# Attention outputs computed with time on rows and turned by three transposes, in place of nine partial copies

### What does this kernel compute?

```python
for t in range(S):                       # S = 768, D = 48, B = 4, H = 8
    state = alpha[:, :, t, :, None] * state + einsum('bhd,bhe->bhde', k[:, :, t], v[:, :, t])
    y[:, :, t] = einsum('bhd,bhde->bhe', q[:, :, t], state)
x = y.transpose(0, 2, 1, 3).reshape(B, S, H * D)
# network 1: mixes x with its predecessor in time, then
r * (relu(xk @ w_k) ** 2 @ w_v)          # r = sigmoid(xr @ w_r)
# network 2: h = relu(x2 @ w_in); (h * sigmoid(conv3(h))) @ w_out
```

### What was edited?

For each pair, the stationary operand of the output products is now the queries or the scores and the moving one is the state (96 columns) or one head's values (48 columns), so that y comes out with time on rows. It needs no `vpad`. ScalarE copies y to SBUF once (`y_copy`). A new step A3, placed one tile of the network after A2 where there is one, transposes three 128x128 blocks into `ps_update` (`turned`) and ScalarE copies them into `xT` at once (`xT_copy`). A3 waits until VectorE has read the state update from `ps_update`; the next chunk's update waits until `xT_copy` has read the bank. GpSimd's wait for the excess check, which went with `vpad`, is kept through a semaphore `raw_free`. In `ORDER` the tile V3 moves ahead of X6 to X8, and V0 stands between A2 and A3 of chunk 2. Left out of the diff below: renamed openings of semaphores, declarations, the lists' unchanged parts and the dropped table of pieces.

```diff
@@ -20,15 +20,17 @@
 
 
 ORDER = ([("R", t) for t in range(6)]
-         + [("A1", 0), ("K", 0), ("K", 1), ("A2", 0), ("K", 2), ("K", 3), ("A1", 1), ("K", 4), ("K", 5),
-            ("A2", 1), ("K", 6), ("A1", 2), ("K", 7), ("A2", 2), ("V", 0), ("X", 0), ("X", 1), ("A1", 3),
-            ("V", 1), ("X", 2), ("A2", 3), ("V", 2), ("X", 3), ("K", 8), ("X", 4), ("K", 9), ("X", 5), ("A1", 4),
-            ("K", 10), ("K", 11), ("A2", 4), ("K", 12), ("K", 13), ("A1", 5), ("K", 14), ("K", 15), ("A2", 5), ("X", 6), ("X", 7), ("X", 8), ("V", 3), ("X", 9),
+         + [("A1", 0), ("K", 0), ("K", 1), ("A2", 0), ("K", 2), ("A3", 0), ("K", 3), ("A1", 1), ("K", 4), ("K", 5),
+            ("A2", 1), ("K", 6), ("A3", 1), ("A1", 2), ("K", 7), ("A2", 2), ("V", 0), ("A3", 2), ("X", 0), ("X", 1),
+            ("A1", 3), ("V", 1), ("X", 2), ("A2", 3), ("V", 2), ("A3", 3), ("X", 3), ("K", 8), ("X", 4), ("K", 9),
+            ("X", 5), ("A1", 4), ("K", 10), ("K", 11), ("A2", 4), ("K", 12), ("A3", 4), ("K", 13), ("A1", 5),
+            ("K", 14), ("K", 15), ("A2", 5), ("V", 3), ("A3", 5), ("X", 6), ("X", 7), ("X", 8), ("X", 9),
             ("V", 4), ("X", 10), ("V", 5), ("X", 11)])
-ATTENTION = ("A1", "A2", "X")
-
-FIRST_ORDER = ([(kind, c) for c in range(NC - 2) for kind in ("A1", "A2")]
-               + [("A1", 4), ("X", 0), ("X", 1), ("X", 2), ("A2", 4), ("A1", 5), ("X", 3), ("X", 4), ("X", 5), ("A2", 5)]
+ATTENTION = ("A1", "A2", "A3", "X")
+
+FIRST_ORDER = ([(kind, c) for c in range(NC - 2) for kind in ("A1", "A2", "A3")]
+               + [("A1", 4), ("X", 0), ("X", 1), ("X", 2), ("A2", 4), ("A3", 4), ("A1", 5), ("X", 3), ("X", 4),
+                  ("X", 5), ("A2", 5), ("A3", 5)]
                + [("X", m) for m in range(6, 12)])
 
 TILES = [step for step in ORDER if step[0] not in ATTENTION]
@@ -305,7 +308,8 @@
 
 
                     hold(sp, kd_done, b, NC, c - 1)
-                    hold(sp, vpad_done, b, NC, c - 1)
+                    hold(sp, qd_done, b, NC, c - 1)
+                    hold(sp, raw_free, b, NC, c - 1)
                     for a in range(2):
                         sp.dma_start(raw[i][64 * a:64 * a + D, :, :, :], qka[b, c, a]).then_inc(raw_in[i], 16)
                     hold(sp, y_done, b, NC, c - 1)
@@ -384,9 +388,7 @@
                     nc.gpsimd.affine_select(out=ident[:, :], in_=ident[:, :], compare_op=ALU.not_equal, fill=1.0,
                                             base=0, pattern=[[-1, P]], channel_multiplier=1).then_inc(consts, 1)
                     for s in state:
-                        nc.gpsimd.memset(s[:, :, :], 0.0)
-                    for t in vpad:
-                        last = nc.gpsimd.memset(t[:, :, :, :], 0.0)
+                        last = nc.gpsimd.memset(s[:, :, :], 0.0)
                     last.then_inc(consts, 1)
                 for s, per in ((mix_lo, NX - len(DVE_LOWS)), (sq_lo, 16)):
                     pool.sem_inc(s, per)
@@ -403,16 +405,12 @@
                 def queries(b, c):
                     i = c % 2
                     hold(pool, decay_done, b, NC, c + 1)
-                    hold(pool, v_in[i], b, 48, 16 * (c // 2 + 1))
+                    hold(pool, raw_in[i], b, 96, 32 * (c // 2 + 1))
                     hold(pool, y_done, b, NC, c - 1)
                     nc.gpsimd.tensor_tensor(qd[i][:, :, :], raw[i][:, 0, :, :], decay[i][:, :, :],
                                             ALU.mult).then_inc(qd_done, 1)
-
-                    wide_ones = ones[:, 0:D].unsqueeze(1).to_broadcast([P, NP, D])
-                    nc.gpsimd.tensor_tensor(vpad[i][:, :, 0, 0:D], vraw[i][:, :, 0:D], wide_ones, ALU.mult)
                     hold(pool, excess_done, b, 2 * NC, 2 * c + 2)
-                    nc.gpsimd.tensor_tensor(vpad[i][:, :, 1, D:PE2], vraw[i][:, :, D:PE2], wide_ones,
-                                            ALU.mult).then_inc(vpad_done, 1)
+                    pool.sem_inc(raw_free, 1)
 
                 def mix_low(b, m):
                     half, r, g = m // 6, m // GD % 2, m % GD
@@ -466,14 +464,18 @@
                     nc.scalar.activation(knat[c % 2][:, :, :].rearrange("p a b -> p (a b)"), ps_knat[:, 0:NP * ROWS],
                                          ACT.Copy).then_inc(knat_done, 1)
 
+                def y_copy(b, c):
+                    hold(act, y_done, b, NC, c + 1)
+                    hold(act, yT_done, b, NC, c)
+                    nc.scalar.activation(y_rows[:, :], ps_y[:, 0:NP * PE2], ACT.Copy).then_inc(y_read, 1)
+
                 def xT_copy(b, c):
-                    hold(act, y_done, b, NC, c + 1)
+                    hold(act, yT_done, b, NC, c + 1)
                     if c == 0:
                         hold(act, mix_done, b, NX, NX)
-                    for m, (p, r0, rows, g, q0) in enumerate(PIECES):
-                        last = nc.scalar.activation(xT[q0:q0 + rows, g, 1 + c * CH:1 + (c + 1) * CH],
-                                                    ps_y[r0:r0 + rows, p * CH:(p + 1) * CH], ACT.Copy)
-                    last.then_inc(xT_done, 1)
+                    nc.scalar.activation(xT[:, :, 1 + c * CH:1 + (c + 1) * CH],
+                                         ps_update[:, 0:GD * P].rearrange("p (g t) -> p g t", g=GD),
+                                         ACT.Copy).then_inc(xT_done, 1)
 
                 def part(b, m):
 
@@ -864,25 +868,39 @@
 
                 def outputs(b, c):
                     i = c % 2
-                    hold(pe, vpad_done, b, NC, c + 1)
+                    hold(pe, v_in[i], b, 48, 16 * (c // 2 + 1))
                     if c < NC - 1:
                         hold(pe, knat_done, b, NC - 1, c + 1)
                         hold(pe, grown_done, b, NC - 1, c)
+                        hold(pe, xT_done, b, NC, c)
                         for p in range(NP):
                             last = nc.tensor.matmul(ps_update[0:ROWS, p * PE2:(p + 1) * PE2], knat[i][:, p, :],
                                                     vraw[i][:, p, :], start=True, stop=True)
                         last.then_inc(update_done, 1)
                     hold(pe, probs_done, b, NC, c + 1)
-                    hold(pe, xT_done, b, NC, c)
+                    hold(pe, y_read, b, NC, c)
                     if c:
                         hold(pe, state_done, b, NC - 1, c)
                     for p in range(NP):
-                        y = ps_y[0:PE2, p * CH:(p + 1) * CH]
                         if c:
-                            nc.tensor.matmul(y, state[i][:, p, :], qd[i][:, p, :], start=True, stop=False)
-                        nc.tensor.matmul(y, vpad[i][:, p, 0, :], probs[i][:, p, :], start=(c == 0), stop=False)
-                        last = nc.tensor.matmul(y, vpad[i][:, p, 1, :], probs[i][:, NP + p, :], start=False, stop=True)
+                            nc.tensor.matmul(ps_y[:, p * PE2:(p + 1) * PE2], qd[i][:, p, :], state[i][:, p, :],
+                                             start=True, stop=False)
+                        for a in range(2):
+                            head = slice(p * PE2 + a * D, p * PE2 + (a + 1) * D)
+                            last = nc.tensor.matmul(ps_y[:, head], probs[i][:, a * NP + p, :],
+                                                    vraw[i][:, p, a * D:(a + 1) * D], start=(c == 0), stop=(c == 0 or a == 1))
                     last.then_inc(y_done, 1)
+
+                def turned(b, c):
+                    hold(pe, y_read, b, NC, c + 1)
+                    if c < NC - 1:
+                        hold(pe, grown_done, b, NC - 1, c + 1)
+                    else:
+                        hold(pe, xT_done, b, NC, c)
+                    for g in range(GD):
+                        last = nc.tensor.transpose(ps_update[:, g * P:(g + 1) * P], y_rows[:, g * P:(g + 1) * P],
+                                                   ident[:, :])
+                    last.then_inc(yT_done, 1)
 
                 def tile(moe, kind, n):
                     t = PLACE[kind, n]
```

More of the change, by code:

```diff
@@ L63 @@
 QUARTERS, DQ = 4, D // 4
-PIECES = [(0, 0, 96, 0, 0), (1, 0, 32, 0, 96), (1, 32, 32, 1, 0), (1, 64, 32, 1, 32),
-          (2, 0, 64, 1, 64), (2, 64, 32, 2, 0), (3, 0, 32, 2, 32), (3, 32, 32, 2, 64), (3, 64, 32, 2, 96)]
 def build(nc, qka, v, mu, w_k, w_v, w_r, w_in, w_out, conv, plain, out, x2_dram, x_general):
@@ L115, in sem, with attention @@
                 return every.enter_context(nc.semaphore(tag + name))
+            def attention(name):
+                return sem(name) if attends else None
             XT = NC if attends else XT_GENERAL
@@ L134, in network @@
                 vraw = [sb(f"vraw{i}", [P, NP, PE2]) for i in range(2)]
-                vpad = [sb(f"vpad{i}", [P, NP, 2, PE2]) for i in range(2)]
                 decay = [sb(f"decay{i}", [ROWS, NP, CH]) for i in range(2)]
@@ L142, in network @@
                 grown = sb("grown", [ROWS, NP, PE2])
+                y_rows = sb("y_rows", [P, NP * PE2])
                 ones = sb("ones", [P, CH])
```

(29 more changed lines are left out.)

### What did one profiled run look like?

How to read it: one execution, slowest core, us unless ns; L and a number is a source line. 1 busy time by engine, 2 the same in 40 slices (tenths; PEclk the granted TensorE clock), 3 DMA queues, 4 the chain that set the end, 5 groups by cost and what they waited for, 6 DMA issues and landing times.

```text
span 671.3 us, 10969 instructions
## 1 busy us (share of the span) xinstructions
PE 588.6 (88%) x3690; PEld 571.7 (85%) x3690; DVE 515.9 (77%) x719; ACT 314.0 (47%) x680; POOL 190.4 (28%) x203
## 2 busy tenths in 40 slices
PE   1575759899899898899798898989999999999994
PEld 1465759898899798899698897979999999999993
DVE  7798899999679999579999627484866866866662
ACT  1554645544345444245444321144656656656451
POOL 4545545434425335325335414140000000000000
PEclk9886889899899899799999899989999999999997
DMA  7642212332003321003310032141021021001002
GB/s 200 199 95 49 59 26 60 83 83 48 24 36 84 91 70 47 26 33 83 92 36 0 23 114 77 55 146 37 1 70 62 11 72 66 5 1 71 0 1 74
DMA packets 19384, 40.43 MB, mean 60 GB/s; under 512 B 2832, under 2 KB 14864, under 8 KB 19344
## 3 DMA queue, kind: packets, MB, share of 16 engines
q1 hardware_dynamic: 15888, 35.22, 19.3%
q10 hardware_dynamic: 3456, 4.72, 2.1%
HBM read 30.49 MB, written 9.44 MB: 59 GB/s over the span
## 4 chain that ended last, share of the span: by engine, by line
PE 34%; DVE 29%; issue 16%; ACT 11%; POOL 4%; DMA 2%; SPq 1%; DVEq 0%; POOLq 0%; ACTq 0%
PE ps_mm L89 8%; PE ps_mm L91 7%; PE ps_mm L90 7%; DVE cv L752 5%; DVE kd L667 5%; DVE gate L760 4%; DVE cv L755 4%; ACT cv L533 4%; ACT gate L539 4%; PE ps_y L882 3%; PE ps_y L883 2%; PE ps_y L884 2%; DVE decay L662 2%; DVE sq L717 2%; ACT h L525 2%
## 5 line engine op out<-in xcount | busy, mean ns | idle before, releaser
L474 ACT ACTIVATE xT<-ps_y 32x128 f32<-32x128 f32 (+2 forms) x216 | 58.3, 270 | 106.0 <-PE ps_y L884 103.7
L441 POOL TENSOR_TENSOR sqs<-sq,sqs 128x384 fp32r<-128x384 f32 x64 | 74.1, 1158 | 99.6 <-DVE sqs L721 70.7
L667 DVE RECIPROCAL kd<-decay 112x512 f32<-112x512 f32 x24 | 80.5, 3353 | 0.8
L89 PE MATMUL ps_mm<-sqs,wv 128*128 128x384 f32 x192 | 67.6, 352 | 6.6 <-POOL sqs L441 6.6
L882 PE MATMUL ps_y<-qd,state 112*96 112x128 f32 x160 | 38.3, 328 | 34.5 <-DVE probs L676 25.6
L89 PE MATMUL ps_mm<-xm_k,wk 128*128 128x384 f32 x192 | 67.4, 351 | 0.0
L91 PE MATMUL ps_mm<-sqs,wv 128*128 128x384 f32 x192 | 65.6, 341 | 0.0
L90 PE MATMUL ps_mm<-sqs,wv 128*128 128x384 f32 x192 | 65.5, 341 | 0.0
L91 PE MATMUL ps_mm<-xm_k,wk 128*128 128x384 f32 x192 | 65.0, 339 | 0.0
L90 PE MATMUL ps_mm<-xm_k,wk 128*128 128x384 f32 x192 | 65.0, 339 | 0.0
L592 ACT ACTIVATE relu<-ps_mm 128x384 f32<-128x384 f32 x64 | 31.3, 492 | 60.0 <-PE ps_mm L91 57.7
(11 more groups left out here) (136 smaller groups left out, 1702.8 us busy)
## 6 DMA issues: line engine op xcount, KB each, us to landing
raw<-in_qka SPq DMA_DIRECT2D x48, 288.0 KB, 4.6
vraw<-in_v SPq DMA_DIRECT2D x24, 192.0 KB, 2.4
x_scratch<-rs ACTq DMA_DIRECT2D x24, 192.0 KB, 1.9
x<-x_scratch SPq DMA_DIRECT2D x12, 384.0 KB, 4.2
out_y<-ys SPq DMA_DIRECT2D x24, 192.0 KB, 2.0
stage<-in_w_in SPq DMA_DIRECT2D x3, 512.0 KB, 4.1
stage<-in_w_out SPq DMA_DIRECT2D x8, 192.0 KB, 3.4
rs<-in_w_k SPq DMA_DIRECT2D x2, 512.0 KB, 8.5
```

The source lines that it names most:

```text
L89: nc.tensor.matmul(out_ap, w_hi, x_hi, start=first, stop=False)
L441: nc.gpsimd.tensor_tensor(sqs[1][:, n % GF, :], sq[n % 2][:, :], sqs[0][:, n % GF, :].bitcast(f32), ALU.subtract).then_inc(sq_lo, 1)
L474: last = nc.scalar.activation(xT[q0:q0 + rows, g, 1 + c * CH:1 + (c + 1) * CH], ps_y[r0:r0 + rows, p * CH:(p + 1) * CH], ACT.Copy)
L667: nc.vector.reciprocal(kd[i][:, :, :], decay[i][:, :, :]).then_inc(inverse_done, 1)
```

### How long did it take before?

| | before |
|---|---|
| median of 3 runs | 674.35 us |
| the profiled execution's own time | 672.87 us |
| its span in the profile | 671.3 us |
| TensorE (PE) busy | 588.6 us, 88% |
| VectorE (DVE) busy | 515.9 us, 77% |
| ScalarE (ACT) busy | 314.0 us, 47% |
| GpSimd (POOL) busy | 190.4 us, 28% |
| the nine copies into `xT` (L474), all 216 | 58.3 us busy, 270 ns each |
| the two `vpad` products (L412, L414), per chunk | 599 and 599 ns (GpSimd) |

### Did it help?

Run time went up by 3.2%.

The kernel after takes 693.88 us (median of 4 runs, 692.98 to 694.38) against 673.47 us for the kernel before in the same comparison: a ratio of 1.0318, 95% interval 1.0283 to 1.0354. It is slower by 20 us; 676 had been predicted, with 684 as the upper bound. The profiled execution took 694.28 us, its span is 692.6 us.

A forecast was written before the change was run, and what follows sets the result against it. VectorE was taken as the limit with attention alone, VectorE and TensorE together in the loop. 674.35 + 3 (TensorE's work) + 3 (A3's wait) + 1 (V3 moved) - 5 (what returns) gave about 676 us, between 668 and 684.

The forecast's parts named there:

- A3's wait for VectorE: In the loop, chunk 1: VectorE reads the update 1 to 2 us after TensorE gets to A3; +1 us a turn.
- the products' price: On TensorE, each chunk: new output products 2.3 to 2.5 us against 2.6; with transposes net 0.2 to 0.4 more, +3 us.
- V3's new place: Before the next batch's scores: X6 to X8 start after V3, mostly hidden by slack; +1 us in all.
- The transposes: On TensorE, each chunk: three transposes with their start take 0.5 us, estimated from four others at 0.60 us.
- What returns: Lighter GpSimd load, knat copy not queued, fewer memsets at the start: -4 us in the first 100 us, -1 later.
- ScalarE's share: With attention alone: the knat copy no longer queues behind nine copies; part of the -5 us, not sized alone.
- GpSimd's share: GpSimd loses 1.2 us of `vpad`, so its lighter load disturbs VectorE less; part of the -5 us, not sized alone.

### Why was the prediction wrong?

The prediction was 676 us, within half a per cent of before, from a sum of +3 us for TensorE's work, +3 for a new wait, +1 for the moved tile V3, and -5 for what ScalarE and GpSimd no longer do. The kernel took 693.88 us, 3.2% more than before (1.0283 to 1.0354).

**The main cause** has two parts, and in the kernel after either alone costs most of it: the new output products, with which TensorE ran at the lower of its two clock levels, and the new step A3's wait for VectorE, behind which the clock fell again. With both undone (output products in their old form, and the transposes in another PSUM bank so that they don't wait for VectorE), and the rest of the change kept, the kernel took 671.7 us. With only the products undone it took 690.7 us, with only the wait undone 688.8 us, with neither 693.9 us. (The new products alone, put into the kernel before with its nine copies, took it from 672.6 to 684.4 us.) The effects don't add up, and that is so in the loop, the stretch between the first masking of scores in it and the last: it took 284.2 us, 284.3 with the products undone, 278.0 with the wait undone and 270.5 with both undone. The granted clock goes the same way, 0.93, 0.95, 0.94 and 0.98. A likely reading is that either of the two is enough to open stretches at the low clock; no run takes this apart further.

**The step that failed: the products' price.** The prediction priced the new output products from columns and weight loads, at the high clock. It put TensorE's extra work at +3 us, all of it in the loop and none with attention alone (the first stage, up to the first masking of scores in the loop), which it expected to get 4 us shorter. That stage got 8.5 us longer. At the high clock the price was nearly right: 0.66 us for a head pair, 2.6 us a chunk, as before, where 2.3 to 2.5 had been estimated. What it left out is that the clock, at which everything on TensorE runs, can change with the form of these products. With attention alone, where VectorE was thought to be the limit, the kernel after ran TensorE at 1.2 GHz until 92.8 us, when the attention steps of this stage were over: a pair took 1.28 us, and an instruction of the scores, which weren't changed, 438 ns from start to end in place of 285 at the high clock (a chunk's sixteen, which overlap, 2.08 us in place of 1.16). The kernel before changed between the levels there. TensorE's busy time from 40 to 70 us went from 19.40 to 26.22 us and this stage from 99.3 to 107.8 us. Four runs show the form of the products to be the cause: the old products, put back alone in the kernel after, brought the stage to 101.2 us; the new ones, put alone into the kernel before, took it from 99.3 to 105.7 us; and twelve useless products a chunk that move 128 columns, added to the kernel after, brought it to 100.9 us and the whole from 693.9 to 682.8 us, while the same twelve moving 48 columns left the clock low and took the stage to 126.8 us, the whole to 712.1 us. In the loop the new form alone cost 6 us (276.5 for 270.4 us), at a granted clock of 0.91 for 0.96.

The Trainium skill, in "TensorE: Matmul & The Clock Gate", section "What's actually happening", says that the clock has two levels and that the low one is the default. The 1.28 and 0.66 us for the same head pair agree with two levels. The same page's section "Seeing it yourself" warns that recorded clock events can't be fully trusted. Here too the granted clock misleads in one place: it reads 1.00 from 40 to 70 us in the kernel after, where every product runs at half pace. Nor does the busy time in the profile tell the level: from 40 to 70 us TensorE was busy 27.48 us with the added products that move 48 columns, at the low level, and 24.38 us with those that move 128, at the high level for nearly all of it.

**A term that was mis-sized: A3's wait for VectorE.** The step that turns y waits until VectorE has read the state update from the bank into which it turns. The prediction saw this wait in chunk 1, at 1 to 2 us (it was 1.8, 1.7 and 1.4 us in the three turns), took some of it for an old wait moved, and gave it 1 us a turn. It did not look at chunk 0 (1.2, 2.2 and 2.2 us), nor at chunk 4, where VectorE has the keys of the next chunk and four more operations before that read: the wait there was 3.98 us in the first turn (2.4 and 1.3 in the others). In the first turn the clock was low after it, and the tiles and scores behind it ran at the low level for 9.4 us. TensorE waited 18.1 us in this way in the loop. That old waits would go was right: all of TensorE's idle time in the loop rose by 1.2 us only, from 20.8 to 22.0. The loss shows as busy time, 262.1 us for 249.6, at a granted clock of 0.93 for 0.96, with the transposes' work in it. With the old products, where it is the only suspect left, the wait made the loop 284.3 us long; without it 270.5. With the new products undoing it was worth 6.2 us there (284.2 to 278.0).

**V3's new place, +1 us:** not seen. With both causes undone and V3 still in its new place the loop took 270.5 us, against 270.4 before. The loop of the same code differs by up to 3 us between profiles, so an effect of 1 us could hide in that.

**The transposes, 0.5 us a chunk:** right, 0.52 us for three at the high clock. At the low one, with attention alone, they took 0.90 us, six times.

**What returns, -5 us:** not found where it was put. The kernel with both causes undone has ScalarE's share of it and still ends attention alone at 101.8 us against 99.3, and its loop is that of before; in all it is 0.3% faster (0.9942 to 0.9997), and in the profiles that comes after the loop's last masking of scores, where the prediction had put at most 1 us of it (298.0 us for 301.6 to the end). GpSimd's share comes with the new products only, since the old ones need the values padded by zeros, so no run shows it by itself; that part is open. VectorE, which was to be disturbed less by it, was no less busy with attention alone in the kernel after: 82.9 us, 82.7 before. ScalarE's 36 us less of work brought nothing that shows beside the cost of the transposes and of TensorE's waits for ScalarE's copy ahead of them (0.58 us a chunk with attention alone); the prediction had called it nearly all off the path before it counted on a gain.

What stays open: why the clock took 3.1 us to rise after one gap in the kernel before (171.2 to 174.3 us) and 9.4 after one in the kernel after; output products stood behind the first, transposes, wide tiles and scores behind the second, and no run took these apart. It is open too why the kernel with both undone has a higher granted clock in the loop than the kernel before (0.98 for 0.96).

### What carries over to other kernels?

When the shape of a small product changes, look at what it does to TensorE's clock and not only at its own time: read the pace of an instruction that wasn't changed (here the scores, 285 or 438 ns) in the same stage before and after. If it has slowed, more or wider moving work can make the kernel faster, as twelve added products a chunk that move 128 columns did here by 11 us. And before a step is put into a PSUM bank that another engine still reads, look in every chunk for how far that engine is behind at that point, the worst one above all: turning into another bank was worth 19 us here once the products were the old ones (690.7 to 671.7 us), and 5 us with the new ones (693.9 to 688.8).

### What did the runs show of the hardware that was not expected?

- At the high clock two fp32 products with 128 stationary and 48 moving columns took 0.40 us (168.73 to 169.13), two with 96 stationary and 128 moving 0.44. With 128 stationary and 128 moving, six took 1.37 us (43.11 to 44.48, in the kernel with such products added), 0.23 each: 48 moving columns in place of 128 saved little.
- In the kernel after TensorE stayed at its low clock until 92.8 us, through all attention steps ahead of the loop, though busy 26.22 of the 30 us from 40 to 70 us, with output products that move 48 and 96 columns; it was high for nearly all of these 30 us (a pair in 0.67 us) when twelve products a chunk that move 128 columns stood among them.
- The granted clock read 1.00 in this stage of the kernel after, though the pace of the instructions was half. It read 0.77 in the kernel before, which was the faster one there.
